# A stage table of their own for the first steps, and unread identity products in the first preparation

## The diff under test

The steps `ru`, `ak`, `rv` are split into a product and a separate VectorE step (`re`, `ae`, `ve`), and `y` into two products and `ye`. From step 2 on these stand where they stood. The first preparation and steps 0 and 1 use a table of their own, `EARLY`, which puts them in other slots; `CUT_AT` has other places. GpSimd's second scaling of step 0 runs behind the making of the masks. TensorE gets 22 products of the identity with itself into a bank that nobody reads then, ahead of the first product, and two or three more behind most products of the first preparation.

```diff
-        SLOT = ("z P", "u", "P", "s", "sum ru", "P", "y", "decay S0 P O0", "s0", "S1 S2 P O1", "ak", "S3 P O2", "rv", "S4 P", "bt kt P", "")
-        CHAIN, NEXT = ("z", "u", "s", "sum", "ru", "y", "decay"), ("s0", "ak", "rv", "bt", "kt")
+        SLOT = ("z P", "u", "P", "s", "sum ru re", "P", "y1 y2 ye", "decay S0 P O0", "s0", "S1 S2 P O1", "ak ae", "S3 P O2",
+                "rv ve", "S4 P", "bt kt P", "")
+        EARLY = ("z", "u", "", "s", "ru sum", "re", "y1", "", "y2 decay O0", "ye S0 O1", "ak S2 O2", "ae s0 S3", "S1 S4 rv", "bt ve", "", "kt")
+        CHAIN, NEXT = ("z", "u", "s", "sum", "ru", "re", "y1", "y2", "ye", "decay"), ("s0", "ak", "ae", "rv", "ve", "bt", "kt")
...
-        CUT_AT = [(-1, i) for i in range(10, 16)] + [(g, i) for g in range(2) for i in range(1, 13)]
+        CUT_AT = [(-1, i) for i in (8, 8, 9, 10, 10, 11)]
+        CUT_AT += [(g, i) for g in range(2) for i in (2, 2, 4, 4, 5, 6, 6, 8, 8, 9, 10, 10)]
...
             for i, (kind, k) in enumerate(PREP):
                 run(kind, 0, k)
-                for step in SLOT[i].split():
+                for step in EARLY[i].split():
...
-                    for step in SLOT[i].split():
+                    for step in (EARLY if g < 2 else SLOT)[i].split():
...
-                if kind == "scale":
+                if kind == "scale" and (g, x) != (0, 3):
                     scale(g, x)
                 if kind == "ready":
                     rest_of_constants()
+                    scale(0, 3)
...
                     pe.wait_ge(e_s0, ends(g))
+                    pe.wait_ge(e_ru, g)
                     tiles(P_C, v, r[g % 2]).then_inc(p_rv, 1)
...
                     pe.wait_ge(t0_ok, g)
+                    pe.wait_ge(e_ru, g)
...
-                if kind == "y":
+                if kind == "y1" and not first(g):
+                    pe.wait_ge(e_s, ends(g + 1))
+                    pe.wait_ge(e_s0, ends(g))
+                    tiles(P_D, s0, r[g % 2], start="first", passes_on=True)
+                if kind == "y2":
                     pe.wait_ge(e_s, ends(g + 1))
                     pe.wait_ge(e_rv, g + 1)
-                    if not first(g):
-                        pe.wait_ge(e_s0, ends(g))
-                        tiles(P_D, s0, r[g % 2], start="first", passes_on=True)
...
+            def keep_busy(n):
+
+                for _ in range(n):
+                    nc.tensor.matmul(bank[7][:, 0:PB], ident[:, :], ident[:, :], start=True, stop=True)
+
+            GAPS = {"n": 3, "seed": 2, "t": 3, "g": 2, "x0": 2, ("t", NL - 1): 0}
+
             def run(kind, g, x):
                 if kind == "ready":
+                    pe.wait_ge(s_const, 2)
+                    keep_busy(22)
                     pe.wait_ge(s_const, NC_FIRST)
                 if kind in ("n", "seed", "t", "g", "x0", "r", "yt", "c", "ak", "rv", "bt", "kt", "s0"):
                     prepare(kind, g, x)
-                elif kind in ("z", "u", "s", "ru", "y"):
+                    if g == 0:
+
+                        keep_busy(GAPS.get((kind, x), GAPS.get(kind, 0)))
+                elif kind in ("z", "u", "s", "ru", "y1", "y2"):
                     chain(kind, g)
...
-                if kind == "ak":
+                if kind == "ae":
                     dve.wait_ge(p_ak, g + 1)
...
-                if kind == "rv":
+                if kind == "ve":
                     dve.wait_ge(p_rv, g + 1)
+                    if g == 0:
+                        dve.wait_ge(s_const, NC_ALL)
...
-                if kind == "ru":
+                if kind == "re":
                     dve.wait_ge(p_ru, g + 1)
...
-                if kind == "y":
+                if kind == "ye":
                     dve.wait_ge(p_y, g + 1)
```

More of the change, by code:

```diff
@@ L192, in raw_dmas, with cuts @@
             return sum(2 if k == 2 else 1 for k in STAGED[i][1])
-        CUT_AT = [(-1, i) for i in range(10, 16)] + [(g, i) for g in range(2) for i in range(1, 13)]
+        CUT_AT = [(-1, i) for i in (8, 8, 9, 10, 10, 11)]
+        CUT_AT += [(g, i) for g in range(2) for i in (2, 2, 4, 4, 5, 6, 6, 8, 8, 9, 10, 10)]
+        def cuts(g, i):
+            return [n for n, at in enumerate(CUT_AT) if at == (g, i)]
         assert len(CUT_AT) == len(PIECES)
@@ L217, in schedule @@
                         run("scale", 1, SCALE.index(step))
-                if (-1, i) in CUT_AT:
-                    run("cut", 0, CUT_AT.index((-1, i)))
+                for n in cuts(-1, i):
+                    run("cut", 0, n)
             for g in range(NS):
@@ L240, in schedule @@
                                 run(kind_, u + (kind_ == "xs"), (m, j))
-                    if (g, i) in CUT_AT:
-                        run("cut", 0, CUT_AT.index((g, i)))
+                    for n in cuts(g, i):
+                        run("cut", 0, n)
                 if u >= 0 and g % 2:
```

## The computation

```python
for t in range(S):
    y[:, :, t] = np.einsum('bhd,bhde->bhe', rt, state)
    Sa = np.einsum('bhde,bhe->bhd', state, at)
    state_decay = state * wt[:, :, None, :] - np.einsum('bhd,bhe->bhde', Sa, bt)
    state = state_decay + np.einsum('bhd,bhe->bhde', vt, kt)
...
h = np.maximum(np.maximum(x @ w1, x @ w2), x @ w3); x2 = h @ w_out    # 320 -> 768 -> 320
h = x2 @ w_in                                                        # 320 -> 2048
out = (h * np.tanh(softplus(h))) @ w_out2                            # 2048 -> 320
```

## The kernel as it stood

| | |
|---|---|
| median of three runs | 1203.55 us (1201.51 to 1206.28) |
| profiled execution: its own time | 1202.61 us |
| profiled execution: span | 1200.6 us |
| TensorE busy (matmul) | 1146.6 us, 95% of the span |
| VectorE, ScalarE, GpSimd busy | 565.8, 565.1, 496.4 us |
| mean granted TensorE clock | 0.99 |

### One profiled run, no edit

The page is one execution under the profiler, slowest core; times in us unless marked ns, Lnnn a source line. Parts: engine busy times, 40 slices in busy tenths (PEclk is TensorE's granted clock), DMA queues, the critical chain, the costliest instruction groups (busy, mean ns, idle before and its releaser), DMA issues.

```text
span 1200.6 us, 49322 instructions
## 1 busy us (share of the span) xinstructions
PE 1146.6 (95%) x22128; PEld 1066.9 (89%) x22128; DVE 565.8 (47%) x962; ACT 565.1 (47%) x1348; POOL 496.4 (41%) x559
## 2 busy tenths in 40 slices
PE   4777999999999999999999999999999999999998
PEld 3667999999999999998999999999999999999888
DVE  5665634644544544552563463463454454443120
ACT  2653355356345445445435526535534634543515
POOL 6663146137137226316316415513703712721706
PEclk9988999999999999999999999999999999999999
DMA  6553124123222323313313313312422222320302
GB/s 187 151 153 98 45 83 116 45 67 91 69 74 79 90 59 78 105 56 75 102 50 85 104 40 89 110 46 67 109 57 77 81 81 64 85 51 15 87 14 66
DMA packets 99569, 96.08 MB, mean 80 GB/s; under 512 B 50976, under 2 KB 82464, under 8 KB 98976
## 3 DMA queue, kind: packets, MB, share of 16 engines
q1 hardware_dynamic: 99360, 92.94, 28.0%
HBM read 85.03 MB, written 3.93 MB: 74 GB/s over the span
## 4 chain that ended last, share of the span: by engine, by line
PE 92%; DVE 4%; issue 1%; ACT 1%; POOL 0%; DMA 0%; ACTq 0%; DVEq 0%
PE bank L598 35%; PE bank L466 20%; PE bank L639 14%; PE bank L621 8%; PE bank L483 3%; PE bank L490 3%; PE bank L506 2%; PE bank L496 2%; PE bank L544 2%; PE bank L572 2%; DVE t_b L811 2%; ACT x_b L660 0%; DVE room L875 0%; DVE suf L779 0%; POOL x_b L435 0%
## 5 line engine op out<-in xcount | busy, mean ns | idle before, releaser
L447 POOL TENSOR_TENSOR gl<-room,gh 128x256 fp32r<-128x256 f32 x192 | 147.9, 772 | 168.8 <-ACT room L740 168.2
L811 DVE TENSOR_TENSOR t_b<-bank,level 128x512 bf16<-128x512 f32 x120 | 82.6, 688 | 238.8 <-PE bank L466 238.8
L453 POOL TENSOR_TENSOR wl<-room,wh 128x320 fp32r<-128x320 f32 x192 | 170.1, 886 | 15.5 <-ACT wh L660 13.9
L660 ACT ACTIVATE x_b<-bank 128x512 bf16<-128x512 f32 x120 | 71.8, 598 | 151.2 <-PE bank L466 150.7
L598 PE MATMUL bank<-x_hi,w_hi 128*128 128x256 f32 x648 | 118.8, 292 | 6.5 <-issue 5.1
L639 PE MATMUL bank<-wh,gh 128*128 128x320 f32 x384 | 121.9, 317 | 0.0
L740 ACT ACTIVATE gh<-bank 128x256 fp32r<-128x256 f32 x192 | 73.9, 385 | 101.6 <-PE bank L598 100.9
L639 PE MATMUL bank<-wl,gh 128*128 128x320 f32 x384 | 118.3, 308 | 0.0
L639 PE MATMUL bank<-wh,gl 128*128 128x320 f32 x384 | 118.2, 308 | 0.0
L598 PE MATMUL bank<-x_hi,w_in_hi 128*128 128x256 f32 x576 | 115.3, 308 | 0.9 <-DVE x_hi L880 0.9
L875 DVE TENSOR_TENSOR room<-bank,room 128x256 f32<-128x256 f32 x144 | 60.9, 423 | 113.8 <-PE bank L598 113.7
(11 more groups left out here) (120 smaller groups left out, 2470.5 us busy)
## 6 DMA issues: line engine op xcount, KB each, us to landing
room<-wo SPq DMA_DIRECT2D x192, 160.0 KB, 2.3
st<-bk SPq DMA_DIRECT2D x24, 512.0 KB, 4.1
dec<-wdec SPq DMA_DIRECT2D x24, 260.0 KB, 3.5
ak<-a_in SPq DMA_DIRECT2D x48, 128.0 KB, 4.1
r<-rv_in SPq DMA_DIRECT2D x24, 256.0 KB, 2.9
v<-rv_in SPq DMA_DIRECT2D x24, 256.0 KB, 3.1
tv<-vt_in SPq DMA_DIRECT2D x48, 80.0 KB, 2.7
vu<-vt_in SPq DMA_DIRECT2D x48, 80.0 KB, 2.7
```

Of the source, the lines that this page charges most:

```text
L447: pool.tensor_tensor(gl[:, n % M2 % GT, :], gr[:, n % GR, :], gh[:, n % M2 % GT, :], ALU.subtract).then_inc(gl_ok, 1)
L453: pool.tensor_tensor(wl[:, n % WS, :], wr[:, n % WR, :], wh[:, n % WS, :], ALU.subtract).then_inc(wl_ok, 1)
L660: return nc.scalar.activation(o, i, ACT.Copy, scale=scale)
L811: nc.vector.tensor_tensor(t_b[:, :, :], pt(P_T), wide(level_mask[x]), ALU.mult).then_inc(e_t, 1)
```

## On the chip

The kernel now needs 0.62% more time.

The changed kernel takes 1212.1 us (median of five runs, 1208.72 to 1213.62), the kernel before 1204.15 beside it: a ratio of 1.0062, with a 95% interval of 1.0041 to 1.0083. It is slower by about 8 us. The prediction was 1196.0 us, in a range up to 1202.5.

A forecast was written before the change was run, and what follows sets the result against it. Latency of hand-overs between TensorE, ScalarE and VectorE was taken to bound the kernel until the first expert product, TensorE's speed after; 4.3 + 5.0 - 2.1 = 7.2 us, rounded to 7.5, gave 1196.0 us, between 1189.5 and 1202.5.

The forecast's parts named there:

- What bounds it: Before the first expert product at 106.15 us: latency of small tiles handed between engines; a microsecond won there reaches the end whole.
- 2.5 us from each of steps 0 and 1: Steps 0 and 1: a preparation product between VectorE's decay and suffix scan and the masked copy TensorE awaits wins 2.5 us each.
- 4.3 us from the first preparation: First preparation: unread products hold TensorE's pace up from 10 us on, winning 0.85, 2.2 and about 1.2 us.
- Key transposes, 0.7 us back in three stages: Key transposes move behind the corrections; their copies stand ahead of the next step's masks, costing 0.7 us in each stage.
- The rival, cuts that meet weights that have not landed: Second step: earlier cuts lack weights, ScalarE delays both steps by several microseconds, pace falls: 1210 us; no separate chance given.

## Looking back

### Why the prediction was wrong

The main cause of the 8 us is VectorE's order. In the first preparation and steps 0 and 1 the new table puts the next-but-one step's second scan and the decay scaling ahead of the first masked copy of the inverse, and TensorE waits for that copy: 1.75, 2.14 and 2.54 us where it had waited 0.89, 0.79 and 0.80. With only these two moved back the changed kernel took 1207.6 us for 1212.1, and with only these two moved ahead in the kernel before it took 1214.2 for 1204.4. Both directions show it. The rest of the 8 us is smaller: with the weight cuts and the key transposes put back too, no loss was left. But no gain was left either: with these three put back and the rest of the change kept, the kernel took 1204.6 us, as before. So the forecast gain of 7.5 us was not only hidden by the loss; it did not come.

Point by point:

- *What bounds it* was right. The first expert product came 10.07 us later and the span grew by 10.2: what is lost ahead of it reaches the end whole.
- *2.5 us from each of steps 0 and 1* is the step that failed, in two ways. I had seen that the decay and the first scan stand ahead of a masked copy, and counted them as gone because the table moves them. First, that time was not there to take: TensorE's wait for that copy was 1.19 us in step 0 and 2.00 in step 1 of the kernel before, and in the new order the scan (58.42 us, 1.24 long) stands directly ahead of the next level's masked copy (59.67). With the order, the cuts and the transposes put back steps 0 and 1 still took 30.07 and 32.52 us, against 29.72 and 31.50, and a gain of 5 us would have been a ratio of 0.996, outside the interval measured there (0.9991 to 1.0015). Second, VectorE's work is the same (565.8 us busy before, 569.6 after), and the table sets 4.65 us of it (1.84 + 1.23 + 1.58 in step 0) ahead of another masked copy, the first one of the inverse. The two steps lost 2.66 and 4.92 us in the profiled execution. I priced the slots that were emptied and not those that were filled. The Trainium skill says in "PSUM — Partial Sum Buffer", section "Engine vs sequencer instructions", that VectorE's queue is strict FIFO (first in, first out); the trace agrees, with the copy starting at 66.61 us right behind the scaling, 2 us after its product had ended.
- *4.3 us from the first preparation* had the right mechanism for the products and no gain at the end. The 32 opening products took 1.15 us for 1.97, and a level of the inverse 2.56 us for 2.90 (21.44 to 24.00 us, before 21.13 to 24.03). In the run with scan and scaling moved back, TensorE reached the product behind the levels at 26.38 us, against 30.01 before, so 3.6 us were there (0.96 of them from an earlier first product, 8.90 us for 9.86). Half of that lasted: GpSimd, still at a cut, then held the correction products up for 2.59 us (0.74 before), the key transposes stood behind them, and the next stage opened at 35.76 us, 1.85 earlier than before. With the unread products alone the kernel took 1205.0 us against 1204.5, inside the noise; in its trace TensorE stood 2.39 us in the middle of a group, went at the slow pace from 22.9 to 25.2 us, and opened the next stage at 37.70 us, for 37.61 before.
- *Key transposes, 0.7 us back in three stages.* Not measured by themselves. The sum counted their copies on VectorE; the trace shows the products on TensorE, which before ran while it would have waited for GpSimd. Between the start of the last correction product and that of the next stage there are now 1.58, 1.58 and 1.59 us, before 0.26, 0.38 and 0.25: 1.2 to 1.3 us in each stage, part of it at the lower clock. In the medians less is left. Undoing the order on VectorE gave 4.5 us, undoing the cuts 1.6, undoing both and the transposes 7.5 (1204.6 us), so 1.4 us are left for the transposes and for what the parts do to each other; an estimate from medians whose intervals overlap.
- *The rival, cuts that meet weights that have not landed,* came true in the trace and was not the cause in the main; that the rival's 1210 us lie near the 1212.1 measured is luck. ScalarE stood 4.93 us in step 1 and TensorE 4.91 behind it, the longest wait of the whole start. Putting the cuts back gave only 1.6 us, with intervals that overlap. A wait of ScalarE of 3.08 us stayed: the load was issued at 86.9 us, behind GpSimd's cut that ended at 86.42, and ScalarE came to it at 91.98. TensorE then waited 3.00 us for GpSimd instead. The cuts alone in the kernel before cost 2 us, and ScalarE waited there by 0.7 us at most. The longest wait of a trace is not its price: while it lasts, other engines do work that would have been waited for next.
- *The rest of the new table* is worth nothing that can be measured: with the order on VectorE, the cuts and the transposes undone and all else kept, the ratio to before was 1.0003 (0.9991 to 1.0015).
- *What stays open.* In the profile of the changed kernel TensorE stopped 2.13 us in the middle of a group at 18.4 us; with scan and scaling moved back it did not, and how often each does so over its runs is not known. Some of the 4.5 us may be that. The other direction, 9.8 us, is free of it: neither of its two kernels has unread products, and neither stops there.

### What to carry to other kernels

When a schedule moves work of an engine that works in order, write down what stands ahead of each hand-over in the new order, not only what has left the old one; the busy time of the engine stays, and it lands in front of something. Test an order in both directions, undone in the new kernel and done alone in the old: here the two differ (4.5 and 9.8 us), and the traces name a reason, that the new table had taken another piece (the copies of `rv`, 1.39 us) out of the same queue. Before counting work that is moved as won, look at how long the waiting engine waited for it: here 1.19 and 2.00 us, for 2.5 each. A kernel bound by hand-overs gains little from a faster engine: of 3.6 us that TensorE had won early in one run 1.85 were left at the next stage, and with the unread products alone nothing was left at the end (ratio 1.0000).

### What the runs showed of the hardware

- The profile's granted clock reads 1.00 in the first 30 us before the change, where sixteen small products take 0.63 us; at 34.62 us, with the same reading, they take 0.44. In 58.7 to 67 us of the kernel before, the column reads 0.50, the 1.2 GHz level, and there sixteen small products take 0.63 us again and 32 f32 ones of the opening size 1.95, as the first did (1.97). So the pace at the start was that of the lower level, whatever the column says. The Trainium skill ("TensorE: Matmul & The Clock Gate", section "What's actually happening") has the lower rate as the default state; the durations of the first products agree.
- The lower level also comes back behind the new waits. After TensorE had waited 4.91 us the granted clock of 94 to 97 us was 0.50, and the opening products at 71.64 and 108.06 us, each behind two of the new waits, took 1.97 us for 1.12 before, so a wait can cost more than its own length.
- TensorE at times stops in the middle of a group of equal products, with nothing to wait for, and the place is fixed in its instructions and not in time. In four of the five profiled kernels with unread products it stops behind the 220th product that the trace counts (2.13 us in the changed kernel; 2.39, 2.95 and 0.48 in others), at 18 to 18.5 us; in the fifth it does not. All five stop again behind 846 to 851 products (0.37 to 1.01 us). The three kernels without unread products stop behind 1480 to 1482, for 1.41 to 1.65 us. 220, 850 and 1480 are 630 apart, five times 126, and the kernel before stops once more, for 0.15 us, 126 products behind its first stop. Ahead of the stop at 18.4 us the DMA is full (busy share 1.05 from 16 to 18.4 us after the change), but it was as full (1.04) in the kernel that did not stop. That TensorE waits there for its next instructions to be loaded is likely; no run isolates it.
